# Attention and gated MLP on one core: band keys from the whole k, v in two loads, and a new order of the prologue and of block 0

## What was changed

- Units 0 to 3 no longer load windows of keys. Their band scores read slices of the whole k, which has 4 columns of zeros ahead of it. Units from 4 on load windows into one buffer of their own.
- v is loaded in two transfers with rows of 2048 bytes instead of one with rows of 4096 bytes.
- q, the windows of keys and k have semaphores of their own.
- The order of the loads and of the work on all four compute engines is new in the prologue and in block 0. The first loads are q, v, the constants and k of unit 0. In block 0, first and second products come in runs of two or three instead of in turn, and GpSimd's differences of w_in and ScalarE's roundings of weights come in long runs.
- Dummy matmuls stand at other places: 30 in all instead of 36 (10 first, then groups of 2).

The diff, cut to its core (of block 0, the first half):

```diff
-        Q_IN, K_WIN, K_IN, V_IN, V_WIN = [P, TB], [P, W, KW], [P, S], [VR, 2, POOL, 2 * D], [P, T * 2 * D]
+        Q_IN, K_WIN, K_IN, V_IN, V_WIN = [P, TB], [P, W, KW], [P, PAD + S], [VR, 2, POOL, 2 * D], [P, T * 2 * D]
 
         def inputs(make, i, *area):
-            return dict(q=make(f"q_t{i}", Q_IN, *area), k_win=make(f"k_win{i}", K_WIN, *area),
-                        k=make(f"k_t{i}", K_IN, *area), v=make(f"v_in{i}", V_IN, *area),
+            return dict(q=make(f"q_t{i}", Q_IN, *area), k=make(f"k_t{i}", K_IN, *area), v=make(f"v_in{i}", V_IN, *area),
                         v_win=make(f"v_win{i}", V_WIN, *area))
 
+        k_win = sb("k_win", K_WIN)
         ins = [inputs(sb, 0), inputs(over, 1, 1), inputs(over, 2, 0), inputs(over, 3, 0)]
...
-        qk_loaded = [sem(f"qk_loaded{i}") for i in range(AHEAD)]
+        q_loaded = [sem(f"q_loaded{i}") for i in range(AHEAD)]
+        k_win_loaded = sem("k_win_loaded")
...
-                def load_qk(n):
+                def load_q(n):
                     if n >= AHEAD:
                         sp.wait_ge(band_scored, freed(n))
                         sp.wait_ge(pooled_scored, freed(n))
-                    i = buffer(n)
-                    sp.dma_start(inp(n)["q"][:], q_l[n]).then_inc(qk_loaded[i], 16)
-                    sp.dma_start(inp(n)["k_win"][:].rearrange("p w k -> p (w k)"), k_win_l[n]).then_inc(qk_loaded[i], 16)
+                    sp.dma_start(inp(n)["q"][:], q_l[n]).then_inc(q_loaded[buffer(n)], 16)
+
+                def load_k_win(n):
+                    if n > AHEAD:
+                        sp.wait_ge(band_scored, n)
+                    sp.dma_start(k_win[:].rearrange("p w k -> p (w k)"), k_win_l[n - AHEAD]).then_inc(k_win_loaded, 16)
 
                 def load_k(n):
                     if n >= AHEAD:
                         sp.wait_ge(k_pooled, freed(n))
+                    if n == AHEAD:
+                        sp.wait_ge(band_scored, 1)
                     sp.dma_start(inp(n)["k"][:], k_l[n]).then_inc(k_loaded[buffer(n)], 16)
 
                 def load_v(n):
                     if n >= AHEAD:
                         sp.wait_ge(v_pooled, freed(n))
-                    sp.dma_start(inp(n)["v"][:].rearrange("g a r c -> g (a r c)"), v_in_l[n]
-                                 ).then_inc(v_loaded[buffer(n)], 16)
+                    for a in range(2):
+                        sp.dma_start(inp(n)["v"][:, a].rearrange("g r c -> g (r c)"), v_in_l[n, a]
+                                     ).then_inc(v_loaded[buffer(n)], 16)
...
+                load_q(0)
+                load_v(0)
                 load_const()
+                load_k(0)
+                load_w_out(0)
+                load_q(2)
+                load_q(1)
+                load_v_win(0)
+                load_k(1)
                 load_w_in(0)
-                load_qk(0)
-                load_v(0)
-                load_k(0)
-                load_qk(1)
-                load_k(1)
-                load_qk(2)
+                load_q(4)
+                load_v(1)
                 load_k(2)
+                load_w_in(2)
+                load_k(3)
                 load_w_in(1)
-                load_v_win(0)
-                load_v(1)
+                load_q(3)
+                load_w_out(1)
+                load_v(3)
+                load_k_win(4)
                 load_v(2)
-                load_w_out(0)
+                load_v(4)
                 load_v_win(1)
-                load_k(3)
-                load_qk(3)
-                load_qk(4)
+                load_k(4)
                 load_v_win(2)
+                load_w_in(4)
+                load_masks()
+                load_w_out(2)
+                load_w_in(3)
+                load_w_in(5)
                 load_v_win(3)
-                load_w_in(2)
...
@@ -426,7 +440,7 @@
                         ALU.add).then_inc(q_pooled, 1)
 
                 def pool_v(n):
-                    pool.wait_ge(v_loaded[buffer(n)], 16 * times(n))
...
                 pool_q(1)
+                pool_q(2)
                 normalize_band(0)
+                pool_v(1)
                 normalize_pooled(0)
-                pool_q(2)
-                pool_v(1)
+                normalize_band(1)
+                low_in(0)
                 normalize_pooled(1)
+                pool_q(3)
+                normalize_band(2)
+                normalize_pooled(2)
                 pool_v(2)
-                pool_q(3)
-                normalize_band(1)
-                low_in(1)
-                normalize_pooled(2)
-                normalize_band(2)
-                pool_q(4)
-                low_in(2)
+                pool_v(3)
                 normalize_pooled(3)
                 normalize_band(3)
+                pool_q(4)
+                pool_v(4)
+                low_in(1)
+                low_in(2)
                 low_in(3)
-                pool_v(3)
-                pool_v(4)
-                normalize_band(4)
-                pool_q(5)
-                normalize_pooled(4)
                 low_in(4)
                 low_in(5)
                 low_in(6)
...
 
                 def band_scores(n):
-                    q_t, k_win = inp(n)["q"], inp(n)["k_win"]
-                    pe.wait_ge(qk_loaded[buffer(n)], 32 * times(n))
+                    q_t = inp(n)["q"]
+                    pe.wait_ge(q_loaded[buffer(n)], 16 * times(n))
+                    if n < AHEAD:
+                        pe.wait_ge(k_loaded[n], 16)
+                    else:
+                        pe.wait_ge(k_win_loaded, 16 * (n - AHEAD + 1))
                     if n < 2:
                         pe.wait_ge(const_rounded, 2)
                     scores_free(n)
@@ -541,12 +559,17 @@
                             nc.tensor.matmul(b[:, h], ident_r[:], mask_r[:], start=True, stop=False)
                     for t in range(T):
                         for c in range(2):
-                            at = WQ * (2 * t + c)
+                            w = 2 * t + c
+                            at = WQ * w
                             for h in range(2):
                                 rows = slice(D * h, D * (h + 1))
+                                if n < AHEAD:
+                                    keys = inp(n)["k"][rows, PAD - REACH + at:PAD - REACH + at + KW]
+                                else:
+                                    keys = k_win[rows, w]
                                 last = nc.tensor.matmul(
                                     b[WK * c:WK * c + WQ, h, KW * t:KW * (t + 1)],
-                                    q_t[rows, at:at + WQ], k_win[rows, 2 * t + c],
+                                    q_t[rows, at:at + WQ], keys,
                                     start=not by_pe, stop=not by_pe or t == T - 1)
...
                         last.then_inc(g_used, 1)
 
                 keep_busy(WARM_UP)
-                keep_busy(BUSY)
-                keep_busy(BUSY)
                 band_scores(0)
                 pooled_scores(0)
                 keep_busy(BUSY)
+                keep_busy(BUSY)
                 band_scores(1)
-                busy_for_outputs(0)
-                keep_busy(BUSY)
                 pooled_scores(1)
-                band_scores(2)
                 keep_busy(BUSY)
                 keep_busy(BUSY)
+                turn_band(0)
+                band_scores(2)
                 pooled_scores(2)
+                keep_busy(BUSY)
                 turn_pooled(0)
-                turn_band(0)
-                busy_for_turns(1)
+                keep_busy(BUSY)
+                turn_band(1)
                 outputs(0)
+                turn_pooled(1)
                 band_scores(3)
-                turn_pooled(1)
                 pooled_scores(3)
+                turn_band(2)
+                turn_pooled(2)
                 busy_for_outputs(1)
-                turn_band(1)
                 outputs(1)
-                busy_for_turns(2)
-                turn_pooled(2)
+                busy_for_turns(3)
+                busy_for_turns(3)
                 band_scores(4)
-                pooled_scores(4)
-                turn_band(2)
-                busy_for_outputs(2)
-                outputs(2)
                 busy_for_turns(3)
                 turn_pooled(3)
+                outputs(2)
                 turn_band(3)
-                busy_for_outputs(3)
+                pooled_scores(4)
                 outputs(3)
                 first_product(0, 0, range(KT - 1))
                 first_product(0, 1, range(KT - 1))
                 first_product(0, 0, range(KT - 1, KT))
                 first_product(0, 1, range(KT - 1, KT))
+                first_product(0, 2)
+                first_product(0, 3)
+                first_product(0, 4)
                 second_product(0, 0)
-                first_product(0, 2)
                 second_product(0, 1)
                 turn_band(4)
...
                 clear()
                 pool_k(0)
+                low_out(0)
```

(233 more changed lines are left out.)

79 lines of the change are left out of this document (24 added, 55 removed).

## The program it belongs to

```python
# q, k, v: (4, 8, 576, 64); w_in: (512, 2048); w_out: (2048, 512), all float32
def attention(q, k, v):
    # pooled: means of 4 tokens, full softmax attention over the 144 pooled tokens, repeated 4 times
    # band: softmax attention of each token over tokens with |i - j| < 4
    return out_up + out_local
x = attention(q, k, v).transpose(0, 2, 1, 3).reshape(4 * 576, 8 * 64)
h = x @ w_in
sp = log1p(exp(h))          # softplus
out = (h * tanh(sp)) @ w_out
```

## Baseline

| what | before |
|---|---|
| median of 3 runs | 506.56 us |
| profiled execution, its time | 506.83 us |
| its span | 505.0 us |
| PE busy | 493.7 us (98%) |
| DVE, ACT, POOL busy | 225.0, 200.5, 118.1 us |
| DMA moved | 40.47 MB, mean 80 GB/s |
| HBM read, written | 35.07 MB, 4.72 MB |

### Its profile

The page is one execution under the profiler, slowest core; times in us unless marked ns, Lnnn a source line. Parts: engine busy times, 40 slices in busy tenths (PEclk is TensorE's granted clock), DMA queues, the critical chain, the costliest instruction groups (busy, mean ns, idle before and its releaser), DMA issues.

```text
span 505.0 us, 10556 instructions
## 1 busy us (share of the span) xinstructions
PE 493.7 (98%) x4272; PEld 437.5 (87%) x4272; DVE 225.0 (45%) x469; ACT 200.5 (40%) x431; POOL 118.1 (23%) x188
## 2 busy tenths in 40 slices
PE   7898999999999999999999999999999999999997
PEld 6677889989889889889888988898898898999996
DVE  2746676636534525445434344245154252232221
ACT  2546686344614414434334444144263342211111
POOL 4772675703123023033032021020120210000000
PEclk9969999999999999999999999999999999999999
DMA  8996273310530320511301211101121000100001
GB/s 272 330 291 201 67 247 105 105 49 9 167 103 3 105 78 27 167 50 57 104 2 55 82 35 55 53 4 55 42 77 55 1 21 1 43 21 1 0 1 62
DMA packets 21745, 40.47 MB, mean 80 GB/s; under 512 B 2497, under 2 KB 8897, under 8 KB 21697
## 3 DMA queue, kind: packets, MB, share of 16 engines
q1 hardware_dynamic: 21696, 39.79, 25.1%
HBM read 35.07 MB, written 4.72 MB: 79 GB/s over the span
## 4 chain that ended last, share of the span: by engine, by line
PE 94%; DMA 2%; SPq 1%; POOL 1%; issue 1%; DVE 0%; ACT 0%; POOLq 0%
PE banks L662 40%; PE banks L677 40%; PE banks L622 3%; PE banks L609 3%; PE banks L547 2%; PE banks L580 2%; DMA v_in<-in_v 2%; PE banks L591 2%; PE banks L562 1%; PE banks L631 1%; SPq L300 0%; SPq L305 0%; POOL v_pool L436 0%; POOL v_half L436 0%; SPq L299 0%
## 5 line engine op out<-in xcount | busy, mean ns | idle before, releaser
L900 DVE CAST g_high<-banks 128x384 fp32r<-128x384 f32 x96 | 53.4, 556 | 176.1 <-PE banks L677 129.5
L662 PE MATMUL banks<-x_high,w_in_high 128*128 128x384 f32 x384 | 130.7, 340 | 0.0
L662 PE MATMUL banks<-x_high,w_in_low 128*128 128x384 f32 x384 | 129.5, 337 | 0.0
L662 PE MATMUL banks<-x_low,w_in_high 128*128 128x384 f32 x384 | 128.8, 336 | 0.0
L1094 ACT ACTIVATE banks<-banks 128x384 f32<-128x384 f32 x96 | 45.6, 476 | 195.2 <-PE banks L662 195.0
L677 PE MATMUL banks<-w_out_high,g_high 128*128 128x512 f32 x288 | 115.2, 400 | 1.3 <-DVE g_low L902 1.3
L677 PE MATMUL banks<-w_out_high,g_low 128*128 128x512 f32 x288 | 113.6, 394 | 0.0
L677 PE MATMUL banks<-w_out_low,g_high 128*128 128x512 f32 x288 | 113.1, 393 | 0.0
L445 POOL TENSOR_TENSOR prob<-prob,small 128x432 f32<-128x432 f32 x24 | 22.3, 929 | 273.6 <-DVE small L864 273.6
L662 PEld LDWEIGHTS banks<-x_high,w_in_high 128*128 128x128 f32 x384 | 72.1, 188 | 3.6
L662 PEld LDWEIGHTS banks<-x_low,w_in_high 128*128 128x128 f32 x384 | 72.1, 188 | 3.2
(11 more groups left out here) (65 smaller groups left out, 485.8 us busy)
## 6 DMA issues: line engine op xcount, KB each, us to landing
v_win<-in_v_win SPq DMA_DIRECT2D x24, 256.0 KB, 3.1
k_win<-in_k_win SPq DMA_DIRECT2D x24, 216.0 KB, 3.7
v_in<-in_v SPq DMA_DIRECT2D x16, 320.0 KB, 5.2
q_t<-in_q SPq DMA_DIRECT2D x24, 192.0 KB, 3.0
k_t<-in_k SPq DMA_DIRECT2D x16, 288.0 KB, 4.6
out<-stage SPq DMA_DIRECT2D x17, 256.0 KB, 2.3
w_in_raw<-in_w_in SPq DMA_DIRECT2D x16, 256.0 KB, 10.7
w_out_raw<-in_w_out SPq DMA_DIRECT2D x16, 256.0 KB, 5.6
```

What stands on the lines that cost most here:

```text
L662: last = nc.tensor.matmul(hidden[:, g % HB, 0:TB], w, x[:, k, cols], start=(k == 0 and i == 0), stop=(k == KT - 1 and i == 2))
L900: nc.vector.tensor_copy(g_high[:, g % GB], x).then_inc(g_rounded, 1)
```

## Expected

TensorE sets the time, so only the first product's start and a 1.32 us gap could move. 2.5 + 1 + 0.5 - 0.3 - 0.7 = 3.0 us off 506.56 gives 503.6 us, 8 in 10 between 500.8 and 506.8.

## Timing with the edit

New time over old: 0.9944, so faster.

| | before | changed |
|---|---|---|
| median, 12 runs each | 506.63 us (504.54 to 508.20) | 503.87 us (501.02 to 505.50) |
| ratio | | 0.9944 [0.9923, 0.9966] |
| profiled execution, its time | 506.83 us | 502.42 us |
| its span, mean granted clock | 505.0 us, 0.986 | 500.6 us, 0.996 |
| HBM read | 35.07 MB | 34.21 MB |

The changed kernel is faster by 0.56%, 2.8 us. One run of that repeat, of 509.90 us at a clock of 0.973, is a slow one and is left out of its ratio.

A forecast was written before the change was run, and what follows sets the result against it.

The forecast's parts named there:

- the loads ahead of unit 3: Prologue: 5.2 MB before, 4.2 MB after, at some 290 GB/s 3.4 us sooner, of which 2.5 us counted.
- GpSimd's differences of w_in going behind the normalizations: Prologue, units 1 to 3: two differences of 1.26 and 1.27 us move behind the normalizations, about another 1 us off.
- The 0.3 us that the prediction took off for unit 0: Prologue: VectorE's difference of w_out 0 stands before unit 0's maxima and waits for a load and a rounding, 0.3 us lost.
- the waits that were feared: Block 0: first products 2, 3 and 4 each want a hidden bank while ScalarE rounds and loads tables, 0.7 us lost.
- The strongest way to the other side: Block 0 starved of banks and activations, three or more handovers of 1.3 us, prologue clock low: about 508 us; slower 0.14.
- The clock term: Prologue, 25 to 40 us: TensorE's granted clock is 0.68; fewer gaps may shorten its short work, 0.5 us off.

The follow-up runs named there:

- that repeat: The changed kernel run again, unedited, on another chip beside the kernel before: 503.99 us, ratio 0.9978 [0.9953, 1.0003].
- the kernel with the sooner start: Old order with the new loads, but unit 0's q, constants and k first, w_in 0 later, GpSimd's differences behind normalizations: 503.33 us, 0.9981 to the kernel before.

## Afterwards

### Why the prediction was right

**The main cause is the bytes.** The change leaves out 0.86 MB of windows of keys for the first four units, while the DMA engines are full and the units wait for their loads. With this data side alone, in the old order everywhere, the kernel took 503.47 us against 504.81 (ratio 0.9968 [0.9939, 0.9997]). With the same 0.86 MB loaded into memory that nobody reads, it was back at 0.9996 [0.9964, 1.0028], and unit 3's scores began at 20.45 us instead of 18.91, waiting 1.35 us for q. In the new order, on one chip, loading the windows or not made 506.32 or 503.82 us. And where runs are compared at the same granted clock, every one of the six kernels that leave the windows out and keep the dummy matmuls in groups of 2, whatever its order, is 1.3 to 1.8 us faster than the kernel before, while the two that load the same bytes differ from it by +0.6 [-0.1, +1.3] and +0.1 [-0.6, +0.7] us.

The prediction gave the loads ahead of unit 3 as 1.0 MB less, and 2.5 us. The mechanism was right. The size is somewhat too large by the data side alone, which measured 0.32%, 1.6 us (its interval reaches from 0.2 to 3.1 us), and 1.3 us [0.8, 1.9] at equal clock.

**The new order did not add its share.** The prediction gave 1 us to GpSimd's differences of w_in going behind the normalizations. The order alone, with the old loads, made the kernel slower, 506.32 us against 504.81 (1.0029 [1.0001, 1.0058]), and with the new loads the changed kernel is not measurably faster than the old order: 1.5 us off against 1.3, at equal clock. This term of the sum is not confirmed. In the changed kernel's trace GpSimd instead waits 1.79 us for v of unit 2, which is loaded late, and then works without a gap until the first product; with that load sooner, GpSimd began on it 1.4 us sooner and the time stayed (504.42 us against 503.99 for the changed kernel on the same chip).

```profile
22.73 0.72 POOL L450 TENSOR_TENSOR v_pool<-v_in 72x256 f32<-72x256 f32 x1 [1.79 <-DMA v_in<-in_v]
```

The 0.3 us that the prediction took off for unit 0, since VectorE's difference of w_out stands before its maxima, had the wrong sign in the traces. The difference takes 0.69 us there, but k of unit 0 comes sooner (VectorE begins on it at 6.56 us instead of 9.68), and unit 0's exponentials start at 10.13 us, not at 12.95.

```profile
12.95 0.57 ACT L1028 ACTIVATE prob<-prob 128x432 f32<-128x432 f32 x1 [6.77 <-DVE prob L838]
...
10.13 0.57 ACT L1048 ACTIVATE prob<-prob 128x432 f32<-128x432 f32 x1 [2.28 <-DVE prob L858]
```

**Block 0 has the waits that were feared, at a size that is open.** The prediction took 0.7 us for runs of first products that want hidden banks while ScalarE rounds weights. From the first product to block 1 the changed kernel takes 80.1 us, against 78.9 before and 78.8 with the old order on the new loads. Its waits stand at the third first product (1.23 us) and at 73.21 us (0.80 us), both for the split of g, and at 79.20 us (0.68 us, for an exponential). But the same block 0 in the kernel with v in one load takes 79.1 us, so the cost is 0.2 to 1.3 us where the first products start at the full clock, and 0.7 lies between. The strongest way to the other side, three handovers of 1.3 us each and about 508 us, asked for more than that.

**The clock term is not confirmed, and the clock's scatter was left out.** The prediction put 0.5 us on a clock that fewer gaps would lift. The change did not lift it: the mean clock is 0.994 and 0.991 in the two sets of 12 runs of the changed kernel, and 0.993 to 0.994 in the 105 runs of the kernel before on three chips. What the prediction did not see is how far the clock moves one and the same program. Of those 105 runs, 12 show a mean granted clock of at least 0.9985 and take 502.5 us on the mean, while the 29 at 0.990 or less take 505.9 us, 3.4 us more. Taking out the 20 dummies between the prologue's matmuls also cost 3.4 us (507.41 against 503.99 us, mean clock 0.977 against 0.991). The 5.5 us between the two first products in the two traces are probably in part this: the profiled execution before had a mean clock of 0.986, the one after 0.996. At full clock on both sides the data side alone is worth 1.3 us (502.5 against 501.2 us, mean of five runs).

The Trainium skill describes such falls of the clock on the page "TensorE: Matmul & The Clock Gate": its section "What's actually happening" has the two levels, 1.2 and 2.4 GHz, and says that the number of matmuls at the low one varies from run to run, and "HAM oscillation — how this bites in real kernels" puts an alternation down to waits for DMA of some 3 to 5 us. The traces agree on the two levels: stretches of 5 us at 0.50 and at 1.00. On the waits they do not settle it. In the trace of the kernel with the sooner start the scores of unit 3 wait only 1.43 us for q, TensorE is busy for 3.00 of 5 us, and 0.64 and 0.68 follow; with the bytes back the same wait is 1.35 us, TensorE is busy for 3.23 of 5 us, and the clock stays at 1.00 for 15 us more.

**So the sum met the time in part by luck.** 503.6 us was forecast and 503.87 measured, but 1 us for GpSimd's order and 0.5 us for the clock are missing, and the bytes gave less than 2.5. Of the 2.8 us measured, 1.3 to 1.5 us are there at equal clock. The rest stands on the other side of the comparison: the 12 runs of the kernel before have a median of 506.63 us, and the same program took 504.81, 505.00 and 505.57 us in three sets of 35 runs, while the changed kernel repeated at 503.99 us, with a ratio of 0.9978 [0.9953, 1.0003]. The clocks of those 12 runs are not on record, so why they are slower stays open. That the changed kernel is faster is shown; whether by 0.2 or 0.6% is not settled, and 0.3%, the 1.5 us at equal clock, is the best estimate.

Left open: whether the split of v into rows of 2048 bytes does anything. With v in one load the changed kernel took 503.82 us, ratio 1.0000 [0.9970, 1.0030]; nothing is shown either way. Which of the four engines' new orders makes the order alone slower was not taken apart; 0.6 us of its 1.5 us are there at equal clock, and the rest goes with a mean clock of 0.989 against 0.994.

### What to carry to other kernels

Where the DMA queue is full from the start and a prologue waits for its loads, leave out what can be read from data that comes anyway: that was the part of this change that paid, and putting the bytes back into dead memory is a cheap test of it. Judge a new order by traces of equal clock: a start that was 1.5 us sooner won nothing in the median here, and its one trace shows a clock of 0.64 and 0.68 behind it. And before comparing two traces of a kernel whose TensorE waits often in the prologue, compare many runs by their granted clock: the two profiled executions are 4.4 us apart here (506.83 and 502.42 us), where the runs at equal clock are 1.5 us apart.

### What the hardware showed that was not expected

- Two times as many dummies in each group of the prologue (4 instead of 2) brought the spread of 12 runs from 4.6 us (500.62 to 505.17) to 1.2 us (502.49 to 503.65) on the old order, with a clock of 0.999 or more in every run, and from 6.2 to 1.4 us in the kernel of the sooner start. On the new order the same step left a mean clock of 0.994 and a spread of 3.7 us. The old order has 13 such groups and the new one 10, at other places; whether the number or the place makes the difference was not tested.
- The mean clock does not tell all: one run without the dummies had 1.000 and still took 507.14 us. What it lost was not traced. And the runs of the kernel before at 0.992 to 0.995 take 506.4 us on the mean, 1.0 us more than those at 0.989 to 0.991.
- With the DMA engines' share at 1.05 to 1.06, the rate differed between stretches of the changed kernel's prologue: 293 GB/s in 13 to 25 us, but 386 GB/s in 25 to 35 us. A full share is no fixed number of bytes. The Trainium skill, page "DMA: Bandwidth & Descriptors", section "Where 436 GB/s comes from", gives about 358 GB/s as the HBM limit of a core; the same page's note on its measured sizes takes that for the share of each core when both of a pair stream. This kernel runs on one core, and 386 GB/s lies above that figure; the measurement decides.
